# First up group of both batches inside the attention branches, and seven products in the second piece

## What was changed

The rounded parts of the up weights get memory of their own, and so does `mix_x`; the other buffers are laid out anew around them. ScalarE rounds the first up weights at the start of the attention's second batch. TensorE issues the first piece's up step for both batches inside the attention branches, and the transposed logits go to bank 5 instead of bank 7. VectorE makes the first sums of x there too, with the last third of the logits copied ahead of the third sum. The second piece uses `up_seven` in both batches.

```diff
-        PLAIN = (0, 1, MS, MS + 1)
+        PLAIN = (0, MS, MS + 1)
...
+        w1_hi = sb(ctx, "w1_hi", [P, 2, 7, 2, P], F32R)
+        w1_lo = sb(ctx, "w1_lo", [P, 2, 7, 2, P], F32R)
...
-        mix_x = w_sum[:, :, :, :].rearrange("p m k n -> p (m k n)").rearrange("p (k n) -> p k n", k=2)
+        mix_x = sb(moe, "mix_x", [P, 2, TH])[:, :, :]
...
     # GpSimd, combine
-                if isinstance(s, int) and s in (2, MS + 2):
-                    pool.wait_ge(s_mlo, 6 if s < MS else 12)
...
     # ScalarE, attention: start of the second batch
                                 with act.If(b):
                                     take_last(QT - 1, QT - 1)
+                                    round_up(0, 0, plain=True)
...
                 act.wait_ge(s_sc, TT * HP)
-                round_up(0, 0, plain=True)
                 take_inverse(TT - 1, inverse_bank(TT - 1))
                 round_down(0, 0)
                 first_rows(TT - 1, 1)
...
     # ScalarE, first pieces
-            weights(1, 1, plain=True)
+            round_mix(0, 0, 0)
             act.sem_inc(s_mcp, 3)
             relu_tile(0, 0, 0, 0, plain=True)
-            for n in range(3):
-                relu_tile(0, 0, 0, n + 1, plain=True)
-                round_mix(0, 0, n)
+            round_mix(0, 0, 1)
+            relu_tile(0, 0, 0, 1, plain=True)
+            relu_tile(0, 0, 0, 2, plain=True)
+            relu_tile(0, 0, 0, 3, plain=True)
+            weights(1, 1)
+            round_mix(0, 0, 2)
             relus(0, 0, 1, plain=True)
-            take_outputs(0, 0, 0)
+            round_last(0, 0)
+            round_mix(1, 0, 0)
+            take_outputs(0, 0, 0, range(4))
+            round_mix(1, 0, 1)
+            take_outputs(0, 0, 0, range(4, TB))
             act.wait_ge(s_sink, SINK_BASE)
             nc.scalar.activation(prob[:, :, :], prob[:, :, :], ACT.Exp, bias=neg_lmax[:, 0:1])\
                 .then_inc(s_sexp, 1)
-            round_mix(1, 0, 0)
-            round_mix(1, 0, 1)
+            round_mix(1, 0, 2)
             take_outputs(0, 0, 1, range(3))
-            round_mix(1, 0, 2)
+            round_last(1, 0)
             take_outputs(0, 0, 1, range(3, TB))
-            for b in range(B):
-                relus(1, 1, b, plain=True)
-                round_last(b, 0)
-            weights(2, 2)
-            for s in range(2, PIECES):
+            for s in range(1, PIECES):
                 relus(s, s, 0)
                 relus(s, s, 1)
                 weights(s + 1, s + 1)
...
     # VectorE, at the end of both attention branches
+            def to_first_piece():
+                mixes[0] = 0
+                difference(0, B12, B11)
+                less(0, B22, mix_x)
+                copy_logits(1)
+                mix_rest(0, 0, 0)
+                relu_rest(0, 0, 0, 0)
+                copy_logits(2)
+                relu_rest(0, 0, 0, 1)
+                relu_rest(0, 0, 0, 2)
...
     # VectorE, behind the branches
-            relu_rest(0, 0, 0, 0)
-            difference(0, B12, B11)
-            relu_rest(0, 0, 0, 1)
-            mix_t2(0, 0)
-            relu_rest(0, 0, 0, 2)
+            relu_rest(0, 0, 0, 3)
             difference(0, B22, B12)
-            relu_rest(0, 0, 0, 3)
             mix_t4(0, 0)
             dve.sem_inc(s_add, 5)
             relu_plain(0, 0, 1)
             difference(1, B12, B11)
+            mix_last_rest(0, 0)
+            mix_t2(1, 0)
             dve.wait_ge(s_across, 1)
             link(nc.vector.tensor_reduce(neg_lmax[:, :], spot(0, 3)[:, 0:P], AX.X, ALU.max, negate=True))
-            mix_t2(1, 0)
             difference(1, B22, B12)
...
     # VectorE, second piece
                 if s == 1:
-                    for b in range(B):
-                        relu_plain(s, s, b)
-                        mix_last_rest(b, 0)
-                else:
-                    relu_group(s, s, 0)
+                    mix_last_rest(1, 0)
+                relu_group(s, s, 0)
...
     # TensorE
             def turn_logits():
+                pe.wait_ge(s_lgc, CH)
                 for t in range(TT):
-                    pe.wait_ge(s_lgc, t // SUB + 1)
-                    last = pe.transpose(bank[7][:, t * 2 * E:(t + 1) * 2 * E], logitT[:, t * P:(t + 1) * P],
+                    last = pe.transpose(bank[5][:, t * 2 * E:(t + 1) * 2 * E], logitT[:, t * P:(t + 1) * P],
                                         ident[0:2 * E, 0:2 * E])
...
                 up_plain(0, 0, 0, between=between)
+                up_plain(0, 0, 1, between=lambda n: pe.wait_ge(s_sink, 2) if n == 2 else None)
...
-            pe.wait_ge(s_sink, 2)
-            up_plain(0, 0, 1)
             down(0, 0, 0)
...
-                if s == 1:
-                    up_plain(s, s, 0)
-                else:
-                    up_seven(s, s, 0, mixed=0 if s == 2 else None)
+                up_seven(s, s, 0, mixed=0 if s == 1 else None)
...
-                if s == 1:
-                    up_plain(s, s, 1)
-                else:
-                    up_seven(s, s, 1, mixed=1 if s == 2 else None, held=rounds["up"])
+                up_seven(s, s, 1, mixed=1 if s == 1 else None, held=rounds.get("up"))
```

More of the change, by code:

```diff
@@ L83, in attention_moe_ffn @@
         banded = sb(ctx, "banded", [P, 1], I32)
+        w1_hi = sb(ctx, "w1_hi", [P, 2, 7, 2, P], F32R)
+        w1_lo = sb(ctx, "w1_lo", [P, 2, 7, 2, P], F32R)
         att = ExitStack()
-        split_hi = sb(att, "split_hi", [P, PIECES, KT, 2 * P], F32R)
-        split_lo = sb(att, "split_lo", [P, PIECES, KT, 2 * P], F32R)
+        split_hi = sb(att, "split_hi", [P, 2, KT, 3 * P], F32R)
+        split_lo = sb(att, "split_lo", [P, 2, KT, 3 * P], F32R)
         q_sb = sb(att, "q_sb", [P, QT, HP, P])
@@ L97, in attention_moe_ffn @@
         x_row = sb(att, "x_row", [P, 2, HD])
-        inv_row = sb(att, "inv_row", [P, H, D])
-        inv_col = sb(att, "inv_col", [P, HD])
         neg_max = sb(att, "neg_max", [P, 2, H])
@@ L107, in attention_moe_ffn @@
         score = sb(band, "score", [P, H, 2, P])
+        inv_row = sb(band, "inv_row", [P, H, D])
+        inv_col = sb(band, "inv_col", [P, HD])
         probT = sb(band, "probT", [P, 2, 2, 2, P])
@@ L132, in attention_moe_ffn @@
         moe = ExitStack()
-        w1_hi = sb(moe, "w1_hi", [P, 2, 7, 2, P], F32R)
-        w1_lo = sb(moe, "w1_lo", [P, 2, 7, 2, P], F32R)
+        mixed_hi = sb(moe, "mixed_hi", [P, B, 3, 2, TH], F32R)
+        mixed_lo = sb(moe, "mixed_lo", [P, B, 3, 2, TH], F32R)
+        w_sum = sb(moe, "w_sum", [P, 3, 2, P])
+        kept = sb(moe, "kept", [P, B, 2, TH])
         w2_hi = sb(moe, "w2_hi", [P, 2, 2, HD], F32R)
         w2_lo = sb(moe, "w2_lo", [P, 2, 2, HD], F32R)
-        mixed_hi = sb(moe, "mixed_hi", [P, B, 3, 2, TH], F32R)
-        mixed_lo = sb(moe, "mixed_lo", [P, B, 3, 2, TH], F32R)
         hid_hi = sb(moe, "hid_hi", [P, B, 2, S], F32R)
@@ L141, in attention_moe_ffn @@
         acc = sb(moe, "acc", [P, TT, HD])
-        w_sum = sb(moe, "w_sum", [P, 3, 2, P])
         pair_sum = sb(moe, "pair_sum", [P, TH])
         spare = sb(moe, "spare", [P, 4, TH])
-        kept = sb(moe, "kept", [P, B, 2, TH])
-        mix_x = w_sum[:, :, :, :].rearrange("p m k n -> p (m k n)").rearrange("p (k n) -> p k n", k=2)
+        mix_x = sb(moe, "mix_x", [P, 2, TH])[:, :, :]
         logitT = spare[0:2 * E, :, :].rearrange("p c n -> p (c n)")
@@ L240, in combined @@
         def combined(s):
-            return 4 * (s - 1) if not isinstance(s, int) or s < MS else 4 * (s - 3)
+            return 4 * s if not isinstance(s, int) or s < MS else 4 * (s - 2)
         def score_keys(h):
@@ L270, in split_of @@
         def split_of(parts, i):
-            return parts[:, i % 2, :, 0:P], parts[:, 2 + i % 2, :, :]
+            return parts[:, i % 2, :, 0:P], parts[:, i % 2, :, P:3 * P]
         def raw_of(i):
@@ L837, in copy_logits, with hidden, relu_rest @@
                     .then_inc(s_lgc, 1)
+            def hidden(b, k):
+                cols = slice(k % 2 * TH, (k % 2 + 1) * TH)
+                return hid_lo[:, b, k // 2, cols], f32(hid_hi[:, b, k // 2, cols])
+            def relu_rest(g, j, b, n):
+                rest, first = hidden(b, ORDER[n])
+                dve.wait_ge(s_hhi, g * 4 + (n + 1))
+                nc.vector.scalar_tensor_tensor(out=rest, in0=parts(j, b)[ORDER[n]], scalar=0.0, in1=first,
+                                               op0=ALU.max, op1=ALU.subtract).then_inc(s_hlo, 1)
@@ new lines, in _, with mixing, quarter, difference @@
+            mixes = [0]
+            def mixing(ins):
+                mixes[0] += 1
+                ins.then_inc(s_mix, 1)
+                dve.wait_ge(s_mix, mixes[0])
+            def quarter(x, b, kh, l):
+                return f32(x[:, 2 * kh:2 * kh + 2, half(b, l)])
+            def difference(b, plus, minus):
+                mixing(nc.vector.tensor_tensor(out=mix_x, in0=quarter(xT_hi, b, *plus), in1=quarter(xT_hi, b, *minus),
```

(58 more changed lines are left out.)

## What the kernel has to compute

```python
# attention: local band of 96 keys and 8 global keys, slopes by head
x = softmax_banded(q, k) @ v                    # (1536, 512)
# experts
logits = x @ w_gate                             # 8 experts
P = np.exp(logits - logits.max())
for _ in range(8):
    P /= P.sum(1, keepdims=True) + 1e-09
    P /= P.sum(0, keepdims=True) + 1e-09
    P *= N / E
for e in range(E):
    out += P[:, e:e + 1] * (np.maximum(x @ w1[e], 0.0) @ w2[e])
# feed-forward
h = out @ w_in
y = (h * (1.0 / (1.0 + np.exp(-1.702 * h)))) @ w_out
```

## Where the time went without the edit

| | |
|---|---|
| median time | 1367.95 us (1367.39 to 1368.0, 3 runs) |
| profiled execution | 1367.98 us, its span 1366.1 us |
| TensorE busy | 1353.2 us, 99% |
| VectorE busy | 863.9 us, 63% |
| ScalarE busy | 494.4 us, 36% |
| GpSimd busy | 394.7 us, 29% |
| share of TensorE in the chain that ended last | 96% |
| mean granted clock of TensorE | 0.999 |

### Profiler output for the unedited kernel

The page is one execution under the profiler, slowest core; times in us unless marked ns, Lnnn a source line. Parts: engine busy times, 40 slices in busy tenths (PEclk is TensorE's granted clock), DMA queues, the critical chain, the costliest instruction groups (busy, mean ns, idle before and its releaser), DMA issues.

```text
span 1366.1 us, 21107 instructions
## 1 busy us (share of the span) xinstructions
PE 1353.2 (99%) x7190; PEld 1207.8 (88%) x7190; DVE 863.9 (63%) x1625; ACT 494.4 (36%) x1015; POOL 394.7 (29%) x297
## 2 busy tenths in 40 slices
PE   8999999999999999999999999999999999999999
PEld 6778999999999999999999999999999998888888
DVE  6768676656655555565655555565565578666666
ACT  6863224333322222333332222333333245443332
POOL 2340322222333322222233332222223210233320
PEclk9999999999999999999999999999999999999999
DMA  7501000101011110000001110000000110011102
GB/s 257 207 32 32 32 31 32 32 31 32 32 35 43 46 31 31 31 31 31 31 31 45 38 41 31 31 31 31 32 32 31 48 46 1 31 32 46 36 13 93
DMA packets 19090, 60.73 MB, mean 44 GB/s; under 512 B 2624, under 2 KB 3648, under 8 KB 18496
## 3 DMA queue, kind: packets, MB, share of 16 engines
q1 hardware_dynamic: 19008, 59.80, 12.9%
HBM read 56.64 MB, written 3.15 MB: 44 GB/s over the span
## 4 chain that ended last, share of the span: by engine, by line
PE 96%; DVE 2%; ACT 1%; POOL 0%; issue 0%; DMA 0%; POOLq 0%; ACTq 0%; DVEq 0%
PE bank L1385 16%; PE bank L1386 16%; PE bank L1387 16%; PE bank L1326 14%; PE bank L1329 14%; PE bank L1328 14%; PE bank L1470 2%; PE bank L1455 2%; PE bank L1435 2%; PE bank L1479 0%; PE bank L1588 0%; POOL bias L360 0%; PE bank L1289 0%; DVE bank L1030 0%; DMA cnt_i<-counts 0%
## 5 line engine op out<-in xcount | busy, mean ns | idle before, releaser
L1385 PE MATMUL bank<-w_hi,hid_hi 128*128 128x512 f32 x960 | 374.5, 390 | 1.3 <-DVE hid_lo L1035 1.3
L1386 PE MATMUL bank<-w_lo,hid_hi 128*128 128x512 f32 x960 | 373.8, 389 | 0.0
L1387 PE MATMUL bank<-w_hi,hid_lo 128*128 128x512 f32 x960 | 373.7, 389 | 0.0
L1113 DVE SCALAR_TENSOR_TENSOR acc<-bank,prob,acc 128x512 f32<-128x512 f32 x336 | 252.0, 750 | 178.1 <-PE bank L1387 176.3
L416 POOL TENSOR_TENSOR w_lo<-raw_up,w_hi 128x1024 fp32r<-128x1024 f32 x40 | 97.2, 2430 | 787.0 <-ACT w_hi L446 787.0
L1326 PE MATMUL bank<-xT_hi,w_hi 128*128 128x384 f32 x704 | 237.8, 338 | 4.4 <-issue 2.3
L1329 PE MATMUL bank<-xT_hi,w_lo 128*128 128x384 f32 x704 | 237.2, 337 | 0.0
L1328 PE MATMUL bank<-xT_lo,w_hi 128*128 128x384 f32 x704 | 236.7, 336 | 0.0
L554 ACT COPY spare<-bank 128x384 f32<-128x384 f32 x72 | 34.5, 479 | 527.1 <-PE bank L1329 527.1
L1385 PEld LDWEIGHTS bank<-w_hi,hid_hi 128*128 128x128 f32 x960 | 180.2, 188 | 37.9 <-issue 2.0
L1387 PEld LDWEIGHTS bank<-w_hi,hid_lo 128*128 128x128 f32 x960 | 180.2, 188 | 37.6
(11 more groups left out here) (123 smaller groups left out, 1513.3 us busy)
## 6 DMA issues: line engine op xcount, KB each, us to landing
raw_up<-w_up SPq DMA_DIRECT2D x40, 512.0 KB, 3.2
raw_dn<-w_down SPq DMA_DIRECT2D x40, 512.0 KB, 3.3
k_sb<-k_band SPq DMA_DIRECT2D x6, 512.0 KB, 6.9
v_sb<-v_band SPq DMA_DIRECT2D x6, 512.0 KB, 7.7
y<-acc SPq DMA_DIRECT2D x12, 256.0 KB, 2.1
q_sb<-qT SPq DMA_DIRECT2D x8, 256.0 KB, 4.6
k_sb<-k_band SPq DMA_DIRECT2D x2, 1024.0 KB, 10.9
v_sb<-v_band SPq DMA_DIRECT2D x2, 1024.0 KB, 13.0
```

The source lines that it names most:

```text
L1113: last = nc.vector.scalar_tensor_tensor(out=acc[:, i, :], in0=y, scalar=share, in1=acc[:, i, :], op0=ALU.mult, op1=ALU.add)
L1385: pe.matmul(dst, hi, w2_hi[:, j % 2, f, :], start=(f == 0), stop=False)
L1386: pe.matmul(dst, hi, w2_lo[:, j % 2, f, :], start=False, stop=False)
L1387: last = pe.matmul(dst, lo, w2_hi[:, j % 2, f, :], start=False, stop=(f == 1))
```

## Measured

The kernel needs nearly the same time, 0.24% more.

The changed kernel takes 1371.03 us (median of 14 runs, 1370.28 to 1371.73) against 1367.45 us (14 runs) before: 3.58 us more, a ratio of 1.0024 with a 95% interval of 1.0016 to 1.0033. It is slower.

A forecast was written before the change was run, and what follows sets the result against it. The prediction took TensorE, 99% busy, to bound the kernel. Its terms, 2.1 + 0.5 + 0.3 - 0.2 - 0.1 = 2.6 us off 1367.95 us, gave 1365.3 us, between 1362.8 and 1367.6 us.

The forecast's parts named there:

- Two products fewer: Second piece's up step: seven products instead of eight in both batches, at 1.04 us each; 2.1 us gained.
- The first up step no longer waits for ScalarE: Ahead of the up step, the split of the first up weights no longer waits for ScalarE; 0.5 us gained.
- The gap in front of the second batch's up step only moves: TensorE's 2.31 us gap, read as the branch exit, moves in front of the down step; 0.3 us gained.
- VectorE finishes the second batch's sums just in time: Second piece's up step: VectorE's chain ends about when TensorE wants the first addition; 0.2 us lost.
- One rounding inside the attention: One rounding of 1.05 us moves into ScalarE's attention work; 0.1 us lost.
- The way to a slower time that the prediction named: VectorE's chain late, TensorE idle in the second piece's seven-product step, then half speed: about 1369.0 us; slower, chance 0.06.

## Looking back

### Why the prediction was wrong

The forecast was 1365.3 us, a gain of 2.6 us; the kernel took 1371.03 us against 1367.45 us. The main cause: the change puts work of VectorE and of GpSimd on the same stretch (95 to 122 us), the two block each other, and eleven of VectorE's operations there take 10.1 us longer in all. With GpSimd's work in that stretch left out or put off, and VectorE's and ScalarE's order as in the change, the kernel took 1363.0 us.

- **Two products fewer, 2.1 us.** Right: from the second piece's start to the third piece's first copy it took 2.02 us less.
- **The first up step no longer waits for ScalarE, 0.5 us.** Nearly right: TensorE's wait went from 0.78 us to 0.34 us, and it began 0.33 us earlier.
- **The gap in front of the second batch's up step only moves, with the half-speed matmuls behind it, 0.3 us.** Wrong, to the good side. The gap at the branch went from 2.31 us to 0.80 us, and the matmuls behind it ran at full speed. From the transposed logits to the first down step the change saved 2.94 us (13.17 us before, 10.23 us after), about ten times this term. Why the exit costs less at its new place was not tried.
- **VectorE finishes the second batch's sums just in time, 0.2 us lost.** This is the step that failed. It took each operation at the length it has in the trace before, and put the start of the chain at the maximum, as if what stood ahead of it came on time. Behind the maximum the count was right: 11.7 us forecast, 11.6 us without GpSimd's work, 12.75 us in the change with 2.0 us of waiting for TensorE in it. Ahead of the maximum it priced nothing. TensorE lost 6.1 us up to the end of its spreading there, and 2.45 us more at half speed behind it. A rest took 2.58 us instead of 0.67 us, a small scaling 2.31 us instead of 0.29 us, two sums 2.04 and 3.08 us instead of 0.95 and 0.96 us, seven more operations about 1.4 us instead of 0.96 us. VectorE came to the end of the first batch's sums 7 us later than in the run without GpSimd's work there; the other 3 us went into its idle time.
- **Where the two engines met.** Before the change GpSimd's splits lay between 95 and 105 us, where VectorE idled 3.70 and 5.32 us. The change put VectorE's sums into that idle time and the second piece's sums of weights beside them, which cost 1.3 us of the 10.1 us; 1.9 us more fell on a rest that had begun just ahead of a split and now begins behind it. The other 6.9 us were lost from 108 us on, where VectorE had made sums before too, at their own lengths. There the change had brought GpSimd's work: the second piece's splits, 9 us later than before since ScalarE rounds their weights behind the ReLU tiles, and the third piece's sums of weights, whose wait for VectorE's sums was taken out. With that one wait put back, so that GpSimd makes these sums behind VectorE's, the kernel took 1369.8 us. ScalarE rounding these weights earlier was not tried.
- **One rounding inside the attention, 0.1 us lost.** About right: TensorE waited 0.43 us for ScalarE behind it (at 52.25 us) and was 0.14 us later by the attention's end.
- **What the lateness did.** ScalarE rounds sums of x ahead of the ReLU tiles and, since the change, of the output copies, so it stood 8.00 and 5.11 us waiting for VectorE. TensorE waited 1.25 us in the first down step for a ReLU rest that VectorE makes behind its sums, and 4.09 us ahead of the spreading of the maximum for ScalarE's copies. Its granted clock was 0.50 for somewhat under 6 us behind that, and the second down step took 2.45 us more. With the copies put first the kernel took 1368.7 us: that wait and the slow matmuls went, but 2.4 us of wait came back a step later, since VectorE was as late as before. With both that order and no GpSimd work it took 1363.3 us, as without the reordering. So ScalarE's order of copies carries the delay and doesn't make it.
- **The way to a slower time that the prediction named.** Nearly the right shape (late VectorE, idle TensorE, half speed once more, 1369.0 us), but placed inside the second piece's seven-product step, where the change lost nothing; the loss lay in the two down steps ahead of it. A slower time had 6 chances in 100, and no reason for the lateness was given. One can be read: put GpSimd's rows beside the new place of VectorE's work.

The Trainium skill has this rule on its page "SBUF — State Buffer", under "Who interferes with whom": a VectorE instruction with two inputs in SBUF contends with a GpSimd instruction that reads SBUF, over ports that are an exclusive lock, and the order of issue decides who blocks. The traces agree. Sums with two SBUF inputs went from 0.96 us to as much as 3.08 us. Before the change VectorE's rest began 0.03 us ahead of GpSimd's split (94.89 and 94.92 us) and took its 0.67 us, while the split took 2.93 us; in the change the split began first (94.61 us) and took 2.44 us, and the rest took 2.58 us. They agree on what escapes, too: the operation that reads one input from PSUM took 0.56 us at 111.07 us, inside GpSimd's split of 110.91 to 112.77 us, and 0.56 us without GpSimd. The scaling has one tensor and a column of scalars as inputs and went from 0.29 us to 2.31 us. The same section has an instruction with at most one SBUF input contend only in a two-port mode; in which mode the scaling ran, no trace shows.

### What to carry to other kernels

Idle time of VectorE is worth its length only if GpSimd idles with it, or if the work put there is of the kind that escaped here (one input from PSUM). Before moving VectorE's work, lay its new place over GpSimd's rows. Then ask where the change moves GpSimd's own work: of the 10.1 us of blocking here only 1.3 us fell on sums put into idle time, and 6.9 us stood where GpSimd's operations had newly come. Holding four of them back until the sums were made gave 1.55 us of the loss back, for one wait. And where an in-order engine serves two others, what the bottleneck waits for goes ahead of what a late producer feeds: with the four output copies first the kernel was 0.98 us over the kernel before in place of 3.58 us, though with VectorE on time the same order brought nothing.

### What the runs showed of the hardware

A pause of about the same length ended differently for TensorE's clock. In the kernel before, 2.31 us idle behind twelve 16-column transposes was followed by a granted clock of 0.50 (the stretch from 110 to 112 us). With ScalarE's four output copies put ahead of its rounding, 2.37 us idle behind full-size matmuls was followed by matmuls at full speed, with a granted clock of 1.00 throughout:

```profile
134.00:136.00 2.00, 1.67 (x8) 1.05 (x6) 1.90 (x4) 0.40 (x1) 0.00 (x0) 1.00 0.00 0
136.00:138.00 2.00, 0.00 (x0) 0.00 (x0) 1.83 (x5) 1.90 (x4) 0.00 (x0) 1.00 0.00 0
138.00:140.00 2.00, 1.96 (x12) 1.99 (x13) 1.93 (x3) 0.01 (x1) 0.00 (x0) 1.00 0.00 0
```

The gaps of 0.2 to 0.8 us at the branch, in the trace of the changed kernel and in those of the four experiments, were all followed by full speed, and so were the waits of 1.25 and 1.55 us in the first down step. The two of about 4.1 us ahead of the spreading of the maximum (in the changed kernel and with the one wait back) were followed by half speed. So the price of a gap can't be read from its length alone; each is one execution, and what makes the difference was not tried.
